# Score matmuls of two heads on row halves of the array, and weights loaded straight to their places

## What was changed

A group of the scores is now two tiles, one for each head, of 128 query rows each (the last 64 rows of both heads stay one tile as before). The left operand is no longer padded with zeros: head 0 lies on partitions 0 to 63 and head 1 on 64 to 127, and each pass is two matmuls of 64 rows, written to two different banks. The mask has 128 columns for these tiles. One VectorE instruction takes the maxima of both tiles of a group, one ScalarE and one VectorE instruction evict and split the transposed probabilities of two tiles, and the eviction of q is one instruction instead of two. w1 and w2 are loaded into the tiles of their low parts and split there, w_out into the place where w2 will be; the staging buffers hold w3 alone. The first loads wait for q and w3 of the start. Half of the low parts of w_out and the small gate computations go to GpSimd. `gated` waits for single banks instead of all early products, and the last three early products of w2 use the score banks. The order of the instructions of all engines in the attention is written anew.

```diff
+    GROUPS = ((0, 1), (2, 3), (4, 5), (6, 7), (8,))
+    def tile_width(i):
+        return P * (i // 2 + 1) if i < NT - 1 else S
...
     def score_place(i):
-        return (0, 512, 1024, 0, 512, 1024, 0, 1024, SPLIT)[i]
+        return (0, 512, 512, 1024, 0, 512, 512, 1024, SPLIT)[i]
...
-        qT = [t[:, O_Q:O_Q + 2 * S].rearrange("p (i a r) -> p i a r", i=NT, a=2) for t in ht]
+        qT = [t[:, O_Q:O_Q + QT * P] for t in ht]
...
+        w1_raw = [w32[1][:, cols(c)] for c in range(4)]
+        w2_raw = [w32[3][:, cols(c)] for c in range(4)]
+        wo_raw = w2_raw
...
             def load_w1(c):
-                sp.wait_ge(w3_done, 2 * (2 * c + 1) + 2)
-                load_stage(1, moe_w1[c * P:(c + 1) * P, :])
+                if c == CT - 1:
+                    sp.wait_ge(w_done, FT - 1)
+                sp.dma_start(w1_raw[c], moe_w1[c * P:(c + 1) * P, :]).then_inc(ld_w1[c], 16)
...
-            load_q(0); load_beta(); load_z(0); load_m(0); load_w_out(1); load_w_out(2); load_q(1); load_w_out(3)
+            load_q(0); load_z(0); load_beta(); load_m(0); first_landed(); load_w_out(1); load_q(1); load_w_out(2)
...
+            def first_landed():
+                sp.wait_ge(ld_q, 64)
+                sp.wait_ge(ld_stage[0], 16)
...
-            def maxima(n, i):
-                dve.wait_ge(s_done, tiles(n, i))
+            def maxima(n, g):
+                i, last = GROUPS[g][0], GROUPS[g][-1]
+                dve.wait_ge(s_done, tiles(n, last))
...
-            def scores(n, i):
-                if i == 0:
-                    pe.wait_ge(q_lo, 2 * (n + 1))
+            def scores(n, g):
+                if g == 0:
+                    pe.wait_ge(q_lo, n + 1)
                     pe.wait_ge(k_lo, n + 1)
...
-                if i < 3 and n:
-                    pe.wait_ge(exp_done, tiles(n - 1, 7 if i == 2 else 8))
+                    else:
+                        pe.wait_ge(exp_done, tiles(n - 1))
+                else:
+                    pe.wait_ge(exp_done, tiles(n, (1, 2, 5, 6)[g - 1]))
...
-                freed = {3: 0, 4: 1, 5: 2, 6: 3, 7: 5, 8: 6}.get(i)
-                if freed is not None:
-                    pe.wait_ge(exp_done, tiles(n, freed))
-                at, w = score_place(i), (i + 1) * D
-                pieces = ((0, w),) if w <= 512 else ((0, SPLIT), (SPLIT, w))
-                for k0, k1 in pieces:
-                    for x, y in PASSES:
-                        pe.matmul(ps_flat[:, at + k0:at + k1], qT[x][:, i].rearrange("p a r -> p (a r)"),
-                                  kT[y][:, k0:k1], start=(x, y) == PASSES[0],
-                                  stop=(x, y) == (0, 0) and k1 != w)
-                pe.matmul(ps_flat[:, at + i * D:at + w], identb[:, :], maskb[:, 0:D], start=False, stop=True)\
-                    .then_inc(s_done, 1)
+                heads = [slice(a * D, (a + 1) * D) for a in range(2)]
+                i = GROUPS[g][0]
+                w, both = tile_width(i), i < NT - 1
+                c = slice(i // 2 * P, i // 2 * P + P)
+                for x, y in PASSES:
+                    first, last = (x, y) == PASSES[0], (x, y) == (0, 0)
+                    if both:
+                        for a, r in enumerate(heads):
+                            at = score_place(i + a)
+                            pe.matmul(ps_flat[:, at:at + w], qT[x][r, c], kT[y][r, 0:w], start=first, stop=False)
+                    else:
+                        at = score_place(i)
+                        for k0, k1 in ((0, SPLIT), (SPLIT, w)):
+                            pe.matmul(ps_flat[:, at + k0:at + k1], qT[x][:, 4 * P:], kT[y][:, k0:k1], start=first,
+                                      stop=last and k1 != w)
+                for t in GROUPS[g]:
+                    at = score_place(t)
+                    mask = maskb[:, 0:P] if both else maskb[:, P:P + D]
+                    pe.matmul(ps_flat[:, at + c.start:at + w], identb[:, :], mask, start=False, stop=True)\
+                        .then_inc(s_done, 1)
...
             def gated(t):
...
                         if late >= 2:
                             pe.wait_ge(free, late - 1)
+                        else:
+                            pe.wait_ge(ab0_made, FT - (2, 1, 0, 0)[bank])
...
-            pe.wait_ge(ab0_made, AHEAD)
```

More of the change, by code:

```diff
@@ L56, in blocks, with parts, evicted, maxima_made @@
         return i // 2 + 1
[L58 to L65, removed]
+    def parts(g):
+        return ((0, g + 1),) if g < 3 else ((0, 3), (3, g + 1))
+    PARTS = sum(len(parts(g)) for g in range(len(GROUPS)))
+    def evicted(n, g=len(GROUPS) - 1, part=-1):
+        every = sum(len(parts(t)) for t in range(g))
+        return PARTS * n + every + (len(parts(g)) if part < 0 else part + 1)
+    def maxima_made(n, g):
+        return len(GROUPS) * n + g + 1
     def score_place(i):
-        return (0, 512, 1024, 0, 512, 1024, 0, 1024, SPLIT)[i]
+        return (0, 512, 512, 1024, 0, 512, 512, 1024, SPLIT)[i]
     SUMS = ((0, 4), (4, 7), (7, NT))
@@ L147, in carve @@
             return few[:, at:at + w]
-        negmax, rowsum, rowsum_eps, rowinv = [carve(i * 16, NT) for i in range(4)]
-        norm, norm_eps, norm_rec, norminv = [carve(64 + i * 16, 2 * QT) for i in range(4)]
+        negmax, rowsum_eps, rowinv = [carve(i * 16, NT) for i in range(3)]
+        norm_eps, norminv = [carve(48 + i * 16, 2 * QT) for i in range(2)]
+        rowsum = carve(80, 2 * NT).rearrange("p (i e) -> p i e", e=2)
         beta_sb = sb("beta_sb", [P, H], fp32)
@@ L165, in f @@
             return ap.bitcast(fp32)
-        q3, k3, phi3 = [t.rearrange("p (j a d) -> p j a d", a=2, j=QT) for t in (q_sb[:, :], k_sb[:, :], phi)]
+        q3, k3, phi3 = [t.rearrange("p (j a d) -> p j a d", a=2, j=QT) for t in (q_sb[:, :], k_sb[:, 0:2 * QT * D], phi)]
         v4 = v_sb[:, :].rearrange("p (a j d) -> p a j d", a=2, j=QT)
@@ L179, in tokens, with blocks_of @@
             return ps_flat[rows, bank * 512:bank * 512 + S]
+        def blocks_of(bank):
+            return ps_flat[:, bank * 512:bank * 512 + QT * P]
         def attended(rows):
@@ L188, in q_bank, with b_bank, prob_bank, prob_place @@
             return U_BANK if n == 0 else T_BANK
+        def b_bank(u):
+            return W_BANK if u < FT - 3 else u - (FT - 3)
         def w3_bank(m, h):
             return (3, 2)[h] if m == 0 else ((2, 2), (0, 1))[m % 2][h]
[L193 to L196, removed]
-            return ps_flat[:, at:at + (j1 - j0) * P].rearrange("p (j a r) -> p j a r", a=2, r=D)
-        def prob_home(x, i, part):
-            j0, j1 = parts(i)[part]
+        def prob_bank(i, j):
+            return T_BANK + (i % 4 if i < NT - 1 else j // 3)
+        def prob_place(g, part):
+            j0, j1 = parts(g)[part]
+            at = prob_bank(2 * g, j0) * 512
+            if g < 4:
+                pair = ps_flat[:, at:at + 1024].rearrange("p (a n) -> p a n", a=2)
+                return pair[:, :, j0 * P:j1 * P].rearrange("p a (j r) -> p a j r", r=P)
+            return ps_flat[:, at:at + (j1 - j0) * P].rearrange("p (j a r) -> p j a r", a=2, r=D)
+        def prob_home(x, g, part):
+            j0, j1 = parts(g)[part]
+            if g < 4:
+                rows, at = ((j0, j1), g * P) if part == 0 else ((2, 3), 0)
+                return pT[x][:, rows[0]:rows[1], :, at:at + P].rearrange("p j a r -> p a j r")
             if part == 0:
-                return pT[x][:, j0:j1, :, i * D:(i + 1) * D]
-            at = i * D - 3 * P
-            return pT[x][:, 2, :, at:at + (j1 - j0) * D].rearrange("p a (j r) -> p j a r", r=D)
+                return pT[x][:, j0:j1, :, 4 * P:S]
+            return pT[x][:, 2, :, P:P + (j1 - j0) * D].rearrange("p a (j r) -> p j a r", r=D)
         def keys_of(x, j, a, q0, q1):
@@ L215, in memory_attention_two_moe_kernel @@
         ld_stage = [sem("ld_stage0"), sem("ld_stage1")]
+        ld_wo, ld_w1, ld_w2 = [[sem(f"ld_{w}_{c}") for c in range(4)] for w in ("wo", "w1", "w2")]
+        wo_lo = [sem(f"s_wo{c}_lo") for c in range(4)]
         const_made = sem("const_made")
+        eps_made = sem("eps_made")
+        m_gated = sem("m_gated")
         ident_made = sem("ident_made")
@@ L406, in stage_pair, with wo_pair @@
             return stage[s][:, :].rearrange("p (t n) -> p t n", t=2)
+        def wo_pair(c):
+            return wo_raw[c].rearrange("p (t n) -> p t n", t=2)
         def w3_rows(n):
@@ L587, in normalize @@
                 pool.wait_ge(rowinv_made, rows_inverted(n, i))
[L588 to L591, removed]
+                t = prob[i][:, 0:tile_width(i)]
+                h = 2 * hp + i % 2
+                share = gate_rest[:, h:h + 1] if i < NT - 1 else rest_pair[:, hp:hp + 1]
+                pool.tensor_scalar(t, t, rowinv[:, i:i + 1], share, ALU.mult, ALU.mult)\
                     .then_inc(prob_normed, 1)
@@ L630, in output_lo, with w_out_rest, gate_sum, gate_shares @@
```

(136 more changed lines are left out.)

490 lines of the change are left out of this document (186 added, 304 removed).

## The program it belongs to

```python
scores = (q @ k.T) / 8                     # (2, 8, 576, 576), causal mask -1e9
a = exp(scores - max); a /= sum(a) + 1e-9
local = a @ v
q_p = where(q > 0, q, exp(q) - 1) + 1
mem = (q_p @ M_prev) / (q_p @ z_prev + 1e-6)
g = 1 / (1 + exp(-beta))
x = g * mem + (1 - g) * local              # -> (1152, 512)
x = ((x @ w1) * (x @ w2) @ w3) @ w_out     # w1, w2 (512, 1024), w3 (1024, 1024), w_out (1024, 512)
p = domain_probs / (sum(domain_probs) + 1e-9)
out = sum over e of p[:, e] * (relu(x @ w1_e[e]) @ w2_e[e])
```

## The kernel as it stood

| | |
|---|---|
| time, median of 3 | 719.11 us |
| the profiled execution: its time, its span | 717.84 us, 715.9 us |
| TensorE (PE) busy | 701.8 us, 98% of the span |
| VectorE (DVE) busy | 416.2 us |
| ScalarE (ACT) busy | 279.5 us |
| GpSimd (POOL) busy | 232.1 us |
| PE in the chain that ended last | 94% |
| granted clock of TensorE, mean | 0.995 |
| HBM over the span | 52 GB/s |

### Its profile

One profiled execution on the slowest core, in us unless ns is written; L12 is line 12 of the kernel. 1 busy time (PEld: TensorE's weight loads), 2 busy tenths in 40 slices (PEclk: granted clock), 3 DMA queues, 4 the chain that ended last, 5 costly groups with the idle time before them and its releaser, 6 DMA issues.

```text
span 715.9 us, 11263 instructions
## 1 busy us (share of the span) xinstructions
PE 701.8 (98%) x4278; PEld 645.9 (90%) x4278; DVE 416.2 (58%) x811; ACT 279.5 (39%) x657; POOL 232.1 (32%) x255
## 2 busy tenths in 40 slices
PE   6999999899999999999999999999999999999998
PEld 6788888799998999999989989899899898998986
DVE  5888878887755212277664665346664266661532
ACT  4667657776633222255522324112433034240210
POOL 1566495865740000055440333102422004340000
PEclk8999999999999999999999999999999999999999
DMA  6542432322001000011210023100122001111002
GB/s 172 156 114 80 119 90 68 107 57 57 20 1 60 1 1 0 1 60 60 60 60 1 0 74 103 59 0 0 59 88 88 0 0 59 60 57 44 15 0 73
DMA packets 44340, 37.99 MB, mean 53 GB/s; under 512 B 32912, under 2 KB 33936, under 8 KB 44304
## 3 DMA queue, kind: packets, MB, share of 16 engines
q1 hardware_dynamic: 42672, 36.18, 17.1%
q10 hardware_dynamic: 1632, 1.34, 0.6%
HBM read 35.15 MB, written 2.36 MB: 52 GB/s over the span
## 4 chain that ended last, share of the span: by engine, by line
PE 94%; DVE 2%; DMA 1%; ACT 1%; ACTq 0%; POOL 0%; SPq 0%; issue 0%
PE ps L1603 27%; PE ps L1564 25%; PE ps L1529 9%; PE ps L1544 7%; PE ps L1344 6%; PE ps L1352 4%; PE ps L1401 4%; PE ps L1448 4%; PE ps L1424 3%; PE ps L1294 1%; PE ps L1437 1%; DMA stage<-in_moe_w_out_dram 1%; PE ps L1332 1%; DVE ht_lo L975 1%; PE ps L1404 0%; ACT acc L727 0%
## 5 line engine op out<-in xcount | busy, mean ns | idle before, releaser
L1603 PE MATMUL ps<-ht_lo,ht_hi 128*128 128x512 f32 x288 | 112.2, 390 | 0.0
L1603 PE MATMUL ps<-ht_hi,ht_lo 128*128 128x512 f32 x288 | 112.2, 390 | 0.0
L1603 PE MATMUL ps<-ht_hi 128*128 128x512 f32 x288 | 112.0, 389 | 0.0
L680 POOL TENSOR_TENSOR wb_hi_too<-stage 128x512 f32<-128x512 f32 x8 | 10.4, 1298 | 245.2 <-PE ps L1564 124.9
L727 ACT ACTIVATE ht_lo_too<-ps 128x256 f32<-128x256 f32 (+1 forms) x32 | 13.1, 410 | 135.2 <-PE ps L1564 135.2
L1250 DVE SCALAR_TENSOR_TENSOR acc<-ps,dpe,acc 128x512 f32<-128x512 f32 x27 | 20.2, 750 | 76.3 <-PE ps L1603 76.3
L1603 PEld LDWEIGHTS ps<-ht_hi 128*128 128x128 f32 x288 | 54.1, 188 | 11.3
L1603 PEld LDWEIGHTS ps<-ht_hi,ht_lo 128*128 128x128 f32 x288 | 54.1, 188 | 10.9
L1603 PEld LDWEIGHTS ps<-ht_lo,ht_hi 128*128 128x128 f32 x288 | 54.1, 188 | 10.6
L727 ACT ACTIVATE ht_hi<-ps 128x384 fp32r<-128x384 f32 (+5 forms) x128 | 55.1, 454 | 21.5 <-PE ps L1424 18.0
L1220 DVE SCALAR_TENSOR_TENSOR ht_lo<-ht_lo_too,ht_hi 128x256 fp32r<-128x256 f32 (+1 forms) x96 | 53.2, 581 | 17.5 <-ACT ht_hi L944 16.3
(11 more groups left out here) (223 smaller groups left out, 1921.7 us busy)
## 6 DMA issues: line engine op xcount, KB each, us to landing
stage<-in_moe_w_dram SPq DMA_DIRECT2D x47, 512.0 KB, 3.7
q_sb<-in_q_dram SPq DMA_DIRECT2D x16, 128.0 KB, 2.4
v_sb<-in_v_dram SPq DMA_DIRECT2D x16, 128.0 KB, 2.7
out_dram<-acc SPq DMA_DIRECT2D x8, 256.0 KB, 2.0
k_sb<-in_k_dram SPq DMA_DIRECT2D x14, 128.0 KB, 2.3
stage<-in_moe_w_out_dram SPq DMA_DIRECT2D x3, 512.0 KB, 4.2
stage<-in_moe_w_dram ACTq DMA_DIRECT2D x1, 512.0 KB, 6.1
z_sb<-in_z_prev_dram SPq DMA_DIRECT2D x8, 64.0 KB, 3.4
```

Source lines behind the costliest of these rows:

```text
L1603: i_ = pe.matmul(ps[:, 4 + m % 4, :], ht[x][:, at:at + P], x2b[y][:, ff * 512:(ff + 1) * 512], start=i == 0 and (x, y) == PASSES[0], stop= ...
```

## Measured

The edit saved 0.62% of the run time.

The kernel takes 714.59 us after the change (714.39 to 714.80) against 719.15 us before: 0.9938 of the time, 95% interval 0.9920 to 0.9955, or 4.6 us less. The profiled execution took 714.39 us with a span of 712.6 us, against 717.84 us and 715.9 us, so the trace shows 3.3 us of it. Early on the granted clock lies at its lower level (1.2 of 2.4 GHz), for 6.8 us before and 3.4 us after; in both it fell in or just behind TensorE's waits there (at 12.0 and at 14.3 us). By the stream that fell there (4.2 and 3.4 us) this is worth at most 0.4 us of the difference.

The account below looks back on a forecast made before the run. The prediction took TensorE's own stream to bound the attention. Its terms, 11 - 2.5 - 3 + 3.5 = 9 us saved, gave 710 us, between 703 and 718, with chance 0.80 for faster.

Parts of the forecast that it names:

- The bound: In the attention, TensorE is the limit, busy 33.40 us from 108 us on, where VectorE reaches 31.90 at most.
- the halves run side by side: In the attention's scores, a step streams 5,568 columns instead of 8,640: 1.4 us less a step, 11 us in eight.
- leaving and entering the halves: At the score groups, 64 changes that each drain the array cost up to 10 us; a third, 3 us, was taken.
- The case of full drains: At changes between row halves and whole array, TensorE drains fully: gain only 2 us, 717 us; chance one in five.
- loads in the order of need and the finer wait: In the first 18 us, with TensorE idle for 5.6 us, and at the gated product: 3 to 4 us returned.
- wider masks and one more recall matmul: In the attention, wider masks and one more recall matmul per pass give back about 0.3 us a step, 2.5 us.

## Afterwards

### Why the prediction had the direction and only half of the gain

**The bound was right.** It put the limit of the attention in TensorE's own stream. TensorE is idle for 9.18 us of the 220.45 us up to the gated product before and for 8.61 us of 217.29 us after, and the experiments moved the time by what they did to that stream or to the waits in it.

**The main cause of the 4.6 us** is that the score matmuls of two heads run side by side in two halves of the array's rows, and that most of what this saves is paid again for getting into the halves and out. With the halves alone undone, the two heads in line on the whole array, the kernel took 724.99 us against 714.59 us, 10.4 us more. Some 3 us of that are waits for q, which had to be evicted in three instructions for it, so the halves are worth about 7 us net. Without them the rest of the change (groups of two tiles, new loads, new order) gains nothing: even with these 3 us taken off, the kernel lies 2.8 us above the 719.15 us of before.

**Step: the halves run side by side, which saves 11 us.** The mechanism held: the second matmul of a pair starts 0.004 us after the first, and a pair of 512-column passes takes 0.24 us, where the heads in line take 0.46 us. The saving was larger than the columns say. It was worked out as columns at 0.23 us for 512, but before the change a pass of 64 columns took 0.11 us, as long as one of 128 or 192, and the nine tiles of each step had many of those. By median distances of starts the passes took 35.9 us before, and would take 21.6 us now without the delays at the groups: an estimate of 14 us saved.

**Step: leaving and entering the halves costs 3 us. This is the step that failed.** The prediction had 10 us as the upper end, if the array drained each time, and took a third of it. It is about 9 us. Each group (the three passes of two tiles side by side) pays three times: a 384-column matmul ahead of it takes 0.27 us instead of 0.17 us to the next start, the first pass 0.33 us instead of 0.24 us, the last one 0.32 us to the mask instead of 0.24 us; that is 0.28 us for each of 32 groups. A kernel in which each group leaves the halves and returns once more took 723.70 us, 9.1 us more, which is the same 0.28 us (0.34 us if the 1.8 us by which its waits got shorter are added); the same edit on the kernel without halves took 0.8 us, so the mask between the passes is not what costs. The case of full drains, given one chance in five with 717 us, nearly happened in its price; the time came out 2.4 us lower because the saving was larger. The Trainium skill, TensorEngine Tiling (Array Packing), Key Properties, states that a change of tiling mode drains TensorE; the trace fits that with its 0.28 us a group, but does not show an empty array: by the modelled ends the matmul ahead still overlaps a group's first one by 0.07 us (163.72 and 0.34 long against 163.99). Whether a drain takes the time, or the weight load, which starts only with its own matmul there, was not separated.

**Step: loads in the order of need and the finer wait return 3 to 4 us. This failed too.** Idle time up to the gated product fell by 0.6 us. The 2.6 us wait ahead of the first product with w_out did go, and so did the wait of 0.8 us at the gated product. But two new waits came: 3.2 us for exponentials, 3.0 us of it in the first 25 us, since a group now takes two of the three score banks at once and has to wait for the tile before it, and 1.2 us for the mask. The last came from the order on ScalarE: the exponential of beta stood ahead of the eviction of k, and beta landed at 9.7 us. With k evicted first the kernel took 713.25 us, 1.3 us less. The prediction looked at what the change freed in the early loads and not at what it put into the engines' queues there.

**Step: wider masks and one more recall matmul cost 2.5 us.** Recall takes 10.37 us instead of 9.32 us, and all masks together take 4.9 us to the next matmul instead of 3.8 us. With 2.2 us the term was about right. Put right term by term, the sum is 14 - 2.2 - 9 + 0.6 = 3.4 us, where the traces show 3.2 us up to the gated product: the direction was no luck, and a saving that was larger by 3 us hid half of what the changes cost beyond the 3 us.

**What stays open.** The share of the new places of w1 and w2 was not measured by itself; no wait for their loads is in the list of waits after the change. Of the 5.8 us by which the kernel without halves lies above the kernel before, the traces show 2.4 us as idle TensorE, for which the waits for q's evictions are enough; the rest is spread over many instructions.

### What to carry to other kernels

Two matmuls of 64 rows in the two halves of the array cost one stream, but each stretch of them cost about 0.28 us here, so count the stretches and not only the columns: a stretch of three 512-column pairs still saved 0.40 us, but one of three 128-column pairs only 0.05 us (0.81 us instead of 0.86 us from the transpose ahead of it to the one behind). Read what a change between kinds of matmuls costs from distances between starts (what a matmul takes to the next one of another kind, less what it takes to one of its own), since busy shares count all of it as work. And when an order is written anew, look for the instruction that waits for a load and has unrelated work behind it on its queue: here a load of 32 bytes for each row held up k for 1.65 us.

### What the runs showed of the hardware

- Matmuls on different row halves started out of the order of the program. With three passes of one head written ahead of the three of the other they still started in pairs, 0.010 us apart, and the kernel took 714.81 us against 714.59 us. Whether the chip or the compiled program reordered them is not shown.
- In the usual stream a weight load of 128 rows and columns starts one matmul ahead of its own. At the entry to the halves it starts with its own matmul, 0.25 us after the load unit went idle; so does, at the exit, that of a float32 matmul, after 0.36 us, in the kernel that leaves the halves once more. The load of a bf16 mask started with its own matmul on the whole array too, after 0.27 us and with no delay.
- A bf16 matmul of 128 columns in the middle of float32 passes on the whole array, instead of at their end, changed the time of the kernel by 0.8 us for 32 groups, with intervals that overlap.
